# A fused attention, gated convolution and MLP kernel: a new order of the engines' work between the first tile's gate and its MLP

## The diff under test

Up to the MLP of tile 0 the calls are put in another order on PE, ACT, DVE and POOL. Rows 0 and 1 of xn are made on ACT (with a shift from POOL) and row 2 on DVE; before, ACT made row 0 and DVE rows 1 and 2. The scores of units 3 and 4 are computed earlier. The filler is 12 matmuls of 160 columns in place of 6 of 512. The values of unit 3 (pv_first) move from ahead of the MLP into its third step (s = 2), right ahead of those of unit 4, and are written into halves of the banks of scores that the scores of unit 5 don't use; the transposed probabilities of unit 3 go to the bank m1. Row sums and transposes for unit 4 move from ahead of the MLP and step 1 into steps 0 and 1. A tiny exponential (prepare_exp) stands ahead of unit 3's. In the diff two parts with declarations are left out.

```diff
--- before.py
+++ after.py
@@ -51,7 +51,7 @@
 
 def pv_at(t):
     b = SUB * (t + 1)
-    return {2: [b + 1], 5: [b + 2], 10: [b + 3]} if t == 0 else {0: [b + 1, b + 2], 10: [b + 3]}
+    return {2: [b, b + 1], 5: [b + 2], 10: [b + 3]} if t == 0 else {0: [b + 1, b + 2], 10: [b + 3]}
 
 
 def qk_at(t):
@@ -61,14 +61,14 @@
 
 def inverses_at(t):
     b = SUB * (t + 1)
-    return ({3: b + 2, 6: b + 3} if t == 0 else {1: b + 3}) | {11: b + 4, 12: b + 5}
+    return ({0: b + 1, 3: b + 2, 6: b + 3} if t == 0 else {1: b + 3}) | {11: b + 4, 12: b + 5}
 
 
 
 def transposes_at(t):
     b = SUB * (t + 1)
     both = (0, 1)
-    first = {1: (b + 1, both), 3: (b + 2, both), 8: (b + 3, (0,)), 9: (b + 3, (1,))} if t == 0 else {2: (b + 3, both)}
+    first = {0: (b + 1, (0,)), 1: (b + 1, (1,)), 3: (b + 2, both), 8: (b + 3, (0,)), 9: (b + 3, (1,))} if t == 0 else {2: (b + 3, both)}
     return first | {12: (b + 4, (0,)), 13: (b + 4, (1,)), 14: (b + 5, both)}
 
 
...
@@ -213,13 +214,13 @@
             return (z if U == 1 else scores)[:, :, :]
 
         def first_t_bank(U):
-            return acc[U] if U < SUB else scores[:, 0, :]
+            return acc[U] if U < SUB else m1[:, :]
 
         def pv_first_at(U, i, hp):
 
             blocks = slice((i // 2) * P, (i // 2 + 1) * P)
             if U == SUB:
-                return m1[D * hp:D * (hp + 1), i * P:(i + 1) * P]
+                return scores[D * hp:D * (hp + 1), i // 2, HH * WIN + i % 2 * P:HH * WIN + (i % 2 + 1) * P]
             return (scores if U == 1 else z)[D * (i % 2):D * (i % 2 + 1), hp, blocks]
 
 
@@ -235,7 +236,7 @@
             return m1[:, i * P:(i + 1) * P]
 
         def x_source(U):
-            if right(U):
+            if U == SUB or right(U):
                 return scores[:, :, HH * WIN:].rearrange("p a (e n) -> p a e n", e=2)
             if U < SUB:
                 return (scores if U == 1 else z)[:, :, 0:2 * P].rearrange("p e (a n) -> p a e n", a=2)
...
@@ -329,6 +330,10 @@
                 eng.wait_ge(acc_done, SUB * (t + 1))
             else:
                 eng.wait_ge(ch2_done, (NB - 1) * t + j + 1)
+
+        def xn_until(n, s):
+
+            return SUB * n + s + 1 - min(SUB * n + s, SUB - 1)
 
         def probs_read(eng, U):
             if U < FIRST:
@@ -451,7 +456,6 @@
             for n in range(EARLY + 1, EARLY + SUB):
                 load_piece(n)
             load_qk(5)
-            load_v(5)
             load_qk(6)
             w1_next = EARLY + SUB
             for t in range(NT):
@@ -501,8 +505,6 @@
                     pe.wait_ge(h_done, SUB)
                 if U > 0:
                     wait(pe, sub_done, U if U > 2 and not right(U) else U - 1)
-                if U == FIRST:
-                    pe.wait_ge(first_t_done, FIRST)
                 base = cols_of(U).start
                 for hh in range(HH):
                     for c in range(CPU):
@@ -534,7 +536,8 @@
                     pe.wait_ge(sub_done, [2, 3, 3][U])
                     wait(pe, xraw_done, U - 1)
                 else:
-                    pe.wait_ge(h_done, KB)
+
+                    pe.wait_ge(sub_done, U + 2)
                 for c in range(CPU):
                     for i in range(HH):
                         for hp in range(2):
@@ -553,6 +556,9 @@
                 if right(U):
 
                     pe.wait_ge(sub_done, U + 1)
+                elif U == FIRST:
+
+                    pe.wait_ge(first_t_done, FIRST)
                 else:
                     pe.wait_ge(xraw_done, U)
                 if g == 0:
@@ -621,7 +627,10 @@
                 last.then_inc(y_done, 1)
 
             def transpose_xn(n, s):
-                pe.wait_ge(xn_done, SUB * n + s + 1)
+                if n == 0 and s < SUB - 1:
+                    pe.wait_ge(act_xn_done, s + 1)
+                else:
+                    pe.wait_ge(xn_done, xn_until(n, s))
                 if n == 0:
 
                     if s < 2:
@@ -718,19 +727,17 @@
             for k in range(2):
                 for s in range(SUB):
                     project_part(s, k)
+            qk(3)
             for s in range(SUB):
-                project_part(s, 2)
-                if s == 0:
-                    qk(3)
-                project_part(s, 3)
-
-            keep_busy(6)
+                for k in range(2, KB):
+                    project_part(s, k)
+            qk(4)
             transpose_xn(0, 0)
-            transpose_first(3)
+
+            keep_busy(12, 160)
             transpose_xn(0, 1)
             transpose_xn(0, 2)
-            qk(4)
-            pv_first(3)
+            transpose_first(3)
             for t in range(NT):
                 n = t + 1
                 for s in range(NB):
@@ -739,7 +746,10 @@
                     else:
                         up(t, s)
                     for U in pv_at(t).get(s, []):
-                        pv(U)
+                        if U == SUB:
+                            pv_first(U)
+                        else:
+                            pv(U)
                     for U in qk_at(t).get(s, []):
                         qk(U)
                     if n < NT:
@@ -829,15 +839,21 @@
                         act.wait_ge(pv_done, SUB)
                     if n == 1:
                         lo_wait(act, PIECES - 1)
-                if n == 0:
-
-                    act.wait_ge(xn_done, s + 1)
+                if n == 0 and s == SUB - 1:
+
+                    act.wait_ge(xn_done, 1)
                 act.activation(y[n % 2][:, s, :], y_bank(n, s), ACT.Copy).then_inc(yout_done, 1)
 
-            def normalize_first():
-                act.wait_ge(shift_done, 1)
+            def normalize_first(s):
+                act.wait_ge(shift_done, s + 1)
                 act.wait_ge(hlo_done, KB)
-                act.activation(xn(0), acc[0], ACT.Identity, bias=shift[:], scale=rstd[:, 0:1]).then_inc(xn_done, 1)
+                act.activation(xn(s), acc[s], ACT.Identity, bias=shift[:, s:s + 1],
+                               scale=rstd[:, s:s + 1]).then_inc(act_xn_done, 1)
+
+            def prepare_exp():
+
+                act.wait_ge(init_done, 1)
+                act.activation(spent[:], minus_half[:], ACT.Exp)
 
             def round_xt(n, s):
                 if n > 1 and s < TURNED:
@@ -865,8 +881,8 @@
             first_t_to_sbuf(1)
             split_hi(2)
             first_t_to_sbuf(2)
+            split_hi(3)
             round_x(0)
-            split_hi(3)
             round_x(1)
             round_x(2)
             first_tap(0, 0)
@@ -887,20 +903,21 @@
             gate_sigmoid(0, 3)
             round_h(0, 2)
             round_h(0, 3)
+            prepare_exp()
+            split_hi(10)
             exps(3)
-            split_hi(10)
             split_hi(11)
-            normalize_first()
+            normalize_first(0)
             y_to_sbuf(0, 0)
+            normalize_first(1)
             round_xt(0, 0)
-            first_t_to_sbuf(3)
             round_xt(0, 1)
             round_xt(0, 2)
+            first_t_to_sbuf(3)
             y_to_sbuf(0, 1)
             y_to_sbuf(0, 2)
             split_w2_hi(0)
             exps(4)
-            round_x(3)
             w1_next = EARLY
             for t in range(NT):
                 n = t + 1
@@ -964,11 +981,15 @@
                 dve.tensor_tensor(probs_of(U).rearrange("p (a h) k -> p a h k", a=2), by_head,
                                   top.broadcast_to([P, 2, HH, WIN]), ALU.subtract).then_inc(sub_done, 1)
 
-            def inverses(U):
+            def row_sums(U):
+                dve.wait_ge(exp_done, U + 1)
+                dve.reduce_sum(row_sum[:, U % 2, :], probs_of(U), AX_X).then_inc(rsum_done, 1)
+
+            def inverses(U, summed=False):
                 if U >= UNITS:
                     return
-                dve.wait_ge(exp_done, U + 1)
-                dve.reduce_sum(row_sum[:, U % 2, :], probs_of(U), AX_X).then_inc(rsum_done, 1)
+                if not summed:
+                    row_sums(U)
                 dve.wait_ge(rsum_done, U + 1)
                 dve.tensor_scalar(row_sum[:, U % 2, :], row_sum[:, U % 2, :], 1e-9, None, ALU.add).then_inc(sum_done, 1)
                 dve.wait_ge(sum_done, U + 1)
@@ -1004,6 +1025,9 @@
                     return
                 g = U % SUB
                 dve.wait_ge(pv_done, U + 1)
+                if U == SUB:
+
+                    dve.wait_ge(qk_done, U + 3)
                 if right(U):
 
                     dve.wait_ge(qk_done, min(U + 2, UNITS))
@@ -1053,20 +1077,17 @@
                 dve.wait_ge(mv_done, at + 1)
                 dve.tensor_scalar(var_eps[:, s:s + 1], mean_var[:, s, 1:2], 1e-6, None, ALU.add).then_inc(eps_done, 1)
 
-            def negate_mean():
-                dve.tensor_scalar(neg_mean[:], mean_var[:, 0, 0:1], -1.0, None, ALU.mult).then_inc(neg_done, 1)
+            def negate_mean(s):
```

(45 more changed lines are left out.)

## The computation

```python
# batch 4, 8 heads, 768 rows, head size 64, 8 memory rows; chunks of 32 rows
for c in range(nc):                       # left context 16, right context 8
    k_full = concatenate([mem_k, k[:, :, l_start:r_end]])
    v_full = concatenate([mem_v, v[:, :, l_start:r_end]])
    scores = scale * q_c @ k_full.T
    a = exp(scores - max(scores))
    a = a / (sum(a) + 1e-09)
    out[:, :, c_start:c_end] = a @ v_full
x = out as [batch, seq, 512]
gate_pre = causal depthwise convolution of x with conv_w, 5 taps
x = (sigmoid(gate_pre) * (x @ w_val)) @ w_out
xn = (x - mean(x)) / sqrt(var(x) + 1e-6) * g_ln
return x + relu(xn @ w_ch1) @ w_ch2       # 512 -> 2048 -> 512
```

## The kernel as it stood

| what | before |
|---|---|
| median of 3 runs | 750.39 us |
| the profiled execution's own time | 751.23 us |
| its span in the trace | 749.4 us |
| PE busy | 739.6 us (99%) |
| DVE busy | 389.7 us (52%) |
| ACT busy | 222.8 us (30%) |
| POOL (GpSimd) busy | 155.3 us (21%) |
| granted TensorE clock, mean | 0.999 |

### One profiled run, no edit

How to read it: one execution, slowest core, us unless ns; L and a number is a source line. 1 busy time by engine, 2 the same in 40 slices (tenths; PEclk the granted TensorE clock), 3 DMA queues, 4 the chain that set the end, 5 groups by cost and what they waited for, 6 DMA issues and landing times.

```text
span 749.4 us, 14179 instructions
## 1 busy us (share of the span) xinstructions
PE 739.6 (99%) x5892; PEld 662.1 (88%) x5892; DVE 389.7 (52%) x793; ACT 222.8 (30%) x397; POOL 155.3 (21%) x148
## 2 busy tenths in 40 slices
PE   8999999999999999999999999999999999999997
PEld 6788988999889998899988999889998999988986
DVE  5775865754366633765347562575535734133111
ACT  3776562332312323123232322223321232111110
POOL 4767564201111012110120101201111101000000
PEclk9999999999999999999999999999999999999999
DMA  8757872672256522664246632565323632335432
GB/s 270 240 165 236 327 224 82 197 230 85 86 172 216 189 84 90 191 217 151 81 146 189 211 108 86 177 181 192 113 69 109 197 116 81 103 98 207 129 125 71
DMA packets 64945, 116.88 MB, mean 156 GB/s; under 512 B 30065, under 2 KB 30193, under 8 KB 64881
## 3 DMA queue, kind: packets, MB, share of 16 engines
q1 hardware_dynamic: 64880, 115.97, 48.4%
HBM read 98.12 MB, written 17.83 MB: 155 GB/s over the span
## 4 chain that ended last, share of the span: by engine, by line
PE 95%; DVE 2%; DMA 1%; issue 0%; ACT 0%; POOL 0%; SPq 0%
PE acc L491 12%; PE acc L493 12%; PE acc L492 12%; PE z L491 11%; PE z L493 11%; PE z L492 11%; PE m L493 5%; PE m L492 5%; PE m L491 5%; PE scores L511 2%; PE m L563 2%; PE z L662 1%; PE z L666 1%; PE z L669 1%; PE scores L563 1%; DMA gate_xn<-in_k_t 1%
## 5 line engine op out<-in xcount | busy, mean ns | idle before, releaser
L1084 DVE SCALAR_TENSOR_TENSOR hid_lo<-z,hid_hi 128x384 fp32r<-128x384 f32 x128 | 71.4, 558 | 263.0 <-ACT hid_hi L857 261.5
L857 ACT ACTIVATE hid_hi<-z 128x384 fp32r<-128x384 f32 x128 | 62.7, 490 | 343.6 <-PE z L493 318.7
L491 PE MATMUL z<-xt_hi,w_hi 128*128 128x384 f32 x480 | 162.7, 339 | 0.0
L493 PE MATMUL z<-xt_hi,w_lo 128*128 128x384 f32 x480 | 161.9, 337 | 0.0
L492 PE MATMUL z<-xt_lo,w_hi 128*128 128x384 f32 x480 | 161.7, 337 | 0.0
L491 PE MATMUL acc<-w,hid_hi 128*128 128x512 f32 x384 | 152.7, 398 | 0.0
L493 PE MATMUL acc<-w,hid_lo 128*128 128x512 f32 x384 | 152.0, 396 | 0.0
L492 PE MATMUL acc<-w,hid_hi 128*128 128x512 f32 x384 | 151.5, 395 | 0.0
L491 PEld LDWEIGHTS z<-xt_hi,w_hi 128*128 128x128 f32 x480 | 90.1, 188 | 5.6
L492 PEld LDWEIGHTS z<-xt_lo,w_hi 128*128 128x128 f32 x480 | 90.1, 188 | 5.1
L493 PEld LDWEIGHTS z<-xt_hi,w_lo 128*128 128x128 f32 x480 | 90.1, 188 | 0.0
(11 more groups left out here) (148 smaller groups left out, 846.2 us busy)
## 6 DMA issues: line engine op xcount, KB each, us to landing
w<-w_kept SPq DMA_DIRECT2D x112, 512.0 KB, 3.4
k<-in_k_t SPq DMA_DIRECT2D x23, 384.0 KB, 6.6
w_kept<-w SPq DMA_DIRECT2D x16, 512.0 KB, 5.6
v<-in_v_w SPq DMA_DIRECT2D x20, 384.0 KB, 5.3
out_y<-y SPq DMA_DIRECT2D x24, 256.0 KB, 4.2
q<-in_q_t SPq DMA_DIRECT2D x23, 256.0 KB, 5.5
stage<-in_w SPq DMA_DIRECT2D x18, 256.0 KB, 5.9
y<-in_w SPq DMA_DIRECT2D x14, 256.0 KB, 4.1
```

The lines of the kernel that those rows point to most:

```text
L491: pe.matmul(dst, sh, mh, start=first, stop=False)
L493: return pe.matmul(dst, sl, mh, start=False, stop=last)
L857: act.activation(hid_hi[j % 2][:], z[:, j % 2, 0:TILE], ACT.Relu).then_inc(hidhi_done, 1)
L1084: dve.scalar_tensor_tensor(hid_lo[j % 2][:], z[:, j % 2, 0:TILE], 0.0, hid_hi[j % 2][:].bitcast(F32), ALU.max, ALU.subtract).then_inc(hidl ...
```

## Expected

TensorE was taken as the bound, busy 739.6 of 749.4 us. An MLP start 4.3 us earlier, with 1.8 to 2.3 us staying as cost in the third step, gave about 2.2 us off: 748.2 us, range 747.0 to 750.2.

## Timing with the edit

New time over old: 1.0033, so close to no change.

| what | before | after |
|---|---|---|
| median of 8 runs each, measured together | 751.06 us | 753.75 us |
| range of the runs | 749.37 to 754.18 | 751.18 to 755.83 |
| ratio after to before, 95% interval | | 1.0033 (1.0018 to 1.0048) |
| the profiled execution's own time | 751.23 us | 753.13 us |
| its span | 749.4 us | 751.3 us |

The time was forecast at 748.2 us, with 747.0 to 750.2 as the range. It is above the range, and on the other side of no change.

What follows compares the result with a forecast made beforehand.

Steps and rivals of the forecast that it cites:

- TensorE's own row of work before the MLP: Between gate and second tile, only work or waiting taken out of TensorE's row pays; about 2.2 us off.
- The start of the MLP at 44.3 us: Tile 0: the first hidden matmul starts near 44.3 us where it started at 48.59, 4.3 us earlier.
- the fourth unit's values: Third MLP step: they return, costing 2.0 to 2.5 us, less 0.2 us of the fifth unit's 0.53 us wait covered.
- the later stages: After the early part: TensorE has hardly a wait there, so they pass on the gain of about 2.2 us.
- The way to the other side: ACT's normalising or DVE's transposes delay first relu parts and fifth unit's values over 3 us; about 751.5 us; slower 0.07.

## Review

### Why the prediction was wrong

The main cause: the change moves the load of v for unit 5 (the sixth unit; units and steps are numbered from 0) from 48.7 to 68.7 us. TensorE comes for it in the sixth step of the first MLP at 70.4 us, waits 3.92 us, and then works some 5 us at half its clock, a granted 0.50. That costs 6.1 us against a gain of 2.1 us. It is shown from both sides. With this load alone issued earlier, at 57.7 us, the changed kernel took 747.72 us, 0.9952 (0.9939 to 0.9965) of the kernel before; with this load alone moved late in the kernel before, it took 757.33 us, 1.0072 (1.0056 to 1.0088). The profiled execution of the changed kernel, 3.97 us behind in step 6, was 2.06 us behind at 714 us; where it made up the rest is told in the last part, and is not explained.

**That TensorE's own row of work before the MLP sets the gain, about 2.2 us: right.** The removed pieces were the wait of 0.59 us for h_lo, about 1.8 us of filler and waiting before the first transpose, and half a microsecond around the values of the fourth unit (unit 3). In the trace the changed kernel was 2.14 us ahead in steps 3 and 4 of the MLP, and, with the load issued earlier, still 2.21 us ahead in step 6. This is read from the traces; no run took the pieces out one by one.

**The start of the MLP at 44.3 us, 4.3 us earlier: off by 0.7 us.** It started at 44.96 us. The scores of the fifth unit (unit 4), moved forward, met the load of their keys (0.43 us of waiting), the 12 narrow filler matmuls took 1.38 us (41.79 to 43.17) where about 0.9 was counted, and the first hidden matmul waited 0.30 us for the rounded xt_hi.

**That the fourth unit's values cost 2.0 to 2.5 us in the third step and cover part of the wait of the fifth unit's: right, and the cover was counted too low.** They took 2.06 us, and the values of unit 4 followed at 55.70 us with nothing of the 0.53 us of waiting that stood before them. Together with the later start this makes the same sum.

**That the later stages, with hardly a wait on TensorE, pass the gain on: this step failed.** In the sixth step a wait of 3.92 us opened that the kernel before did not have, and it took the lead with it. The step was read from the trace of the kernel before, where the values of unit 5 did not wait; but there their load had gone out 24 us before TensorE came for them (48.69 to 72.47 us). The diff takes that load out of its place in one deleted line, and puts it behind the fourth step's pieces of w1 by a table that ties it to the values of unit 3. The rows of the queue show it behind them: those pieces waited for GpSimd to free their buffers, and the last two went out at 67.10 us. The buffer itself was free from about 55.7 us on, when unit 3's values were done, so 13 of the 20 us of delay came from the place in the queue.

**The clock: not in the sum at all.** A wait of 3.92 us cost more than itself: the work right behind it took 6.22 us, and 4.08 us in the kernel before. With 16 filler matmuls in place of the wait the granted clock stayed at 1.00 and the same work took 4.07 us. That is about 2.1 us for the clock. Between steps 4 and 6 the filled kernel lost 4.25 us in place of 6.11. The filled kernel's time, 754.31 us, was no lower than the changed kernel's 753.75, and 1.0036 (1.0019 to 1.0054) of the kernel before; with other waits in it and a spread of 5 us, only the traces carry this figure.

**The way to the other side was looked for in the wrong engine.** The prediction named ACT's normalising and DVE's transposes as what could delay the first relu parts and the values of the fifth unit (unit 4), and a time of 751.5 us. Those came on time: the first relu of the MLP was 3.38 us earlier than before (47.63 against 51.01 us), and unit 4's values started at 55.70 us without a wait. The values that waited were those of the next unit, and for a load. With the load issued earlier and all of that left in, the kernel was 0.48% faster than before.

### What to carry to other kernels

When a consumer moves, list every call whose place is derived from the consumer's place, loads above all, and work out for each when it is issued in its own queue, with what stands ahead of it, and when TensorE comes for it. A kernel without waits says nothing about the lead of its loads: read the distance from issue to first use in the trace before, and ask whether the change eats it. Once a buffer's last reader moves behind a stretch of loads that wait for other buffers, issue its reload at the first place after that reader, ahead of them.

### What the runs showed that was not expected

- In both executions with a wait of 3.9 to 4.4 us on TensorE the granted clock went to 0.50 in the wait, and the same work behind it took 2.14 us more (wait 3.92 us) and 1.85 us more (wait 4.38 us; 76.23 to 82.16 us against 4.08), about half of the wait again.
- The kernel with the load issued earlier was 0.48% faster by its median (0.35 to 0.61% by the interval), where its lead of 2.2 us makes 0.3%. Its profiled execution took 748.66 us against 751.23 us for that of the kernel before, 2.57 us less or 0.34%, so what the median has beyond that lies between executions and isn't in these traces. In its trace the lead grows slowly after step 6, from 2.21 us to 2.5 us by 170 us and 3.1 us by 504 us; then TensorE stands still for 1.3 us, and it ends 2.5 us ahead.
- The changed kernel's lag shrinks in the same manner, from 3.97 us in step 6 to 2.06 us at 714 us, while the kernel before with only the late load kept the same distance from 84 to 504 us (5.65 and 5.73 us). Between 140 us and the end the matmuls of the up products show means of 337, 336 and 335 ns in the changed kernel and 339, 337 and 337 ns before, for the same work without waits; over the 420 of each that is 1.8 us of busy time. The down products don't show it (398, 396 and 395 ns against 397, 396 and 394). Why the one order of the program has slightly shorter matmuls was not tried and stays open.
